# Token mixer in three stages: a third result buffer, other load queues and an earlier first tile in the Fourier middle stage

## The diff under test

A third buffer of results, mst2, lies over the place of UR4 to UR7, so group g waits for the stores of g - 3, and tile 4, the first that uses UR4, is loaded only when all stores have landed (at step 1). The loads of traw for group 4 and on are issued by ScalarE's queue, in three parts between its evacuations. The x1 of tiles 0 to 3 is loaded at the beginning of stage B, so that load_u of these tiles loads m_scr alone. Steps -3, -2 and -1 of SyncE come before the stores of groups 6, 9 and 11. VectorE makes the statistics of tiles 0 and 1 behind groups 9 and 13, ScalarE normalises tile 0 behind group 11. Ahead of the last group, TensorE transposes tile 0, and ScalarE and VectorE split it; the last group takes its pairs in the order 1, 2, 3, 0. Tile 1 is normalised behind the last group, and mlp_up of tile 0 waits only for the banks that it writes. All 16 groups are written out on VectorE and ScalarE, where 12 of them stood in a loop.

```diff
...
-        UR = [alloc(C, f"UR{k}", [P, B, D]) for k in range(8)]
+        UR = [alloc(C, f"UR{k}", [P, B, D]) for k in range(4)]
+        V = ExitStack()
+        mst2 = alloc(V, "mst2", [P, 4, B, D])
+        V.close()
+        UR += [alloc(C, f"UR{k}", [P, B, D]) for k in range(4, 8)]
         wth = alloc(C, "wth", [P, D], F32R)
...
-        mst += [alloc(C, "mst1", [P, 4, B, D])]
+        mst += [alloc(C, "mst1", [P, 4, B, D]), mst2]
         w1t = alloc(C, "w1t", [P, F], F32R)
...
-        m_out = [sem(f"m_out{s}") for s in range(2)]
+        m_out = [sem(f"m_out{s}") for s in range(3)]
+        x1_in = sem("x1_in")
...
+        def in_order(g):
+            return (1, 2, 3, 0) if g == NGB - 1 else (0, 1, 2, 3)
+        def part_t(g, part):
+            rows = traw[g % 4]
+            if part == 2:
+                return (rows[2:4].rearrange("p i b d -> p i (b d)"), t_scr[:, NT - 1, 4 * g:4 * g + 4, :])
+            return (rows[part:P:4].rearrange("p i b d -> p i (b d)"), t_scr[part, 0:NT - 1, 4 * g:4 * g + 4, :])
         up_bank = (2, 3, 4, 5, 2, 3)
...
             def store_b(g):
-                rows = mst[g % 2][:].rearrange("p i b d -> p i (b d)")
+                rows = mst[g % 3][:].rearrange("p i b d -> p i (b d)")
                 tiles = m_scr[2 * g:2 * g + 2].rearrange("t (i w a) x -> w a (t i) x", i=2, w=2)
-                out_b = m_out[g % 2]
+                out_b = m_out[g % 3]
                 sp.wait_ge(m_ready, 4 * g + 4)
...
                 sp.wait_ge(b_zero, g + 1)
-                load_t(g)
+                for part in range(3):
+                    into, rows = part_t(g, part)
+                    sp.dma_start(into, rows).then_inc(b_in[g], 16)
...
                 sp.dma_start(mbuf[:], m_scr[ds(n, 1)].rearrange("o p x -> p (o x)")).then_inc(m_in, 16)
+                if isinstance(n, int) and n < 4:
+                    sp.sem_inc(m_in, 64)
+                    return
                 wait(sp, y_out, 16 * (n - 5))
...
+            def load_x1(n):
+                for part, c in quarters(n):
+                    sp.dma_start(flat(tile(n))[part], x1_rows[c:c + 1, 0:32, :].rearrange("o a x -> a (o x)")
+                                 ).then_inc(x1_in, 16)
             def step_c(n, s):
+                if isinstance(n, int) and n == 1:
+                    for k in range(3):
+                        sp.wait_ge(m_out[k], stored(k, (NGB + 2 - k) // 3))
                 if live(n + 3):
...
-                if g == 10:
+                if g == 0:
+                    load_x1(0)
+                    load_x1(1)
+                if g == 1 or g == 2:
+                    load_x1(g + 1)
+                if g == 6:
                     for k in range(2):
...
                     step_c(-3, -3)
-                if g == 12:
+                if g == 9:
                     step_c(-2, -2)
+                if g == 11:
+                    step_c(-1, -1)
                 store_b(g)
-                if g + 4 < NGB:
-                    load_t(g + 4)
-            for k in range(2):
-                sp.wait_ge(m_out[k], stored(k, NGB // 2))
-            step_c(-1, -1)
             run_c(step_c, sp, 0)
...
-            def group_b(j, s):
-                for i in range(4):
-                    q = 16 * j + 4 * s + i
-                    dve.wait_ge(g_evac, q + 1)
-                    even = mst[s % 2][:, i, :, 1:L]
+            def group_b(g):
+                for k, i in enumerate(in_order(g)):
+                    dve.wait_ge(g_evac, 4 * g + k + 1)
+                    even = mst[g % 3][:, i, :, 1:L]
                     hpart = bank[2 * i + 1][:, 0:4 * L].rearrange("p (b l) -> p b l", b=B)[:, :, 1:L]
-                    dve.tensor_tensor(mst[s % 2][:, i, :, D - 1:L:-1], even, hpart, ALU.subtract)
+                    dve.tensor_tensor(mst[g % 3][:, i, :, D - 1:L:-1], even, hpart, ALU.subtract)
                     dve.tensor_tensor(even, even, hpart, ALU.add).then_inc(m_ready, 1)
-            def step_b(j):
-                for s in range(4):
-                    group_b(j, s)
-            with dve.Fori(0, 3) as j:
-                step_b(j)
...
+            def spread(n, s, k):
+                if k == 0:
+                    dve.wait_ge(u_ready, n + 1)
+                for b in (k, k + 1):
+                    dve.bn_stats(stats[:, b, :], tile(s)[:, b, :])
+            def variance(n):
+                dve.drain()
+                for b in range(B):
+                    dve.bn_aggr(mv[:, b, :], stats[:, b, :])
+                dve.drain()
+                wait(dve, un_ready, n)
+                dve.tensor_scalar(ve[:], mv[:, :, 1], 1e-6, None, ALU.add)
+                dve.tensor_scalar(shift_u[:], mv[:, :, 0], -1.0, None, ALU.mult)
+            def seed():
+                dve.drain()
+                dve.tensor_scalar(rstd[:].bitcast(I32), ve[:].bitcast(I32), -0.5, RSQRT_SEED,
+                                  ALU.mult, ALU.add).then_inc(seed_ready, 1)
+            def low_u(n):
+                dve.wait_ge(uh_ready, n + 1)
+                dve.tensor_tensor(ul1[:], bank[0][:], f32(uh1[:]), ALU.subtract)
+                dve.tensor_tensor(ul2[:], bank[1][:], f32(uh2[:]), ALU.subtract).then_inc(ul_ready, 1)
             def step_c(n, s):
...
-            group_b(3, 0)
-            step_c(-2, -2)
-            for s in range(1, 4):
-                group_b(3, s)
-            step_c(-1, -1)
+            for g in range(NGB):
+                if g == NGB - 1:
+                    low_u(0)
+                group_b(g)
+                if g in (9, 13):
+                    n = (9, 13).index(g)
+                    spread(n, n, 0)
+                    spread(n, n, 2)
+                    variance(n)
+                    seed()
             run_c(step_c, dve, 0)
...
                 if live(n + 3):
+                    if isinstance(n, int) and n < 1:
+                        pool.wait_ge(x1_in, 64 * (n + 4))
                     pool.wait_ge(m_in, 80 * (n + 4))
...
-            def group_b(j, s):
-                if not isinstance(j, int) or j or s > 1:
-                    act.wait_ge(m_out[s % 2], stored(s % 2, 2 * j + s // 2))
-                for i in range(4):
-                    act.wait_ge(g_ready, 16 * j + 4 * s + i + 1)
-                    act.activation(mst[s % 2][:, i, :, 0:L + 1],
+            def load_part(g, part):
+                act.wait_ge(g_ready, 4 * (g - 4) + 4)
+                into, rows = part_t(g, part)
+                act.dma_start(into, rows).then_inc(b_in[g % 4], 16)
+            def group_b(g):
+                if g > 2:
+                    act.wait_ge(m_out[g % 3], stored(g % 3, g // 3))
+                for k, i in enumerate(in_order(g)):
+                    act.wait_ge(g_ready, 4 * g + k + 1)
+                    act.activation(mst[g % 3][:, i, :, 0:L + 1],
                                    bank[2 * i][:, 0:4 * (L + 2)].rearrange("p (b l) -> p b l", b=B)[:, :, 0:L + 1],
...
-            def step_b(j):
-                for s in range(4):
-                    group_b(j, s)
+                    if 3 < g + 3 < NGB and g and k < 2:
+                        load_part(g + 3, k + 1)
+                    if k == 3 and g + 4 < NGB:
+                        load_part(g + 4, 0)
             act.wait_ge(cwl_ready, 5)
-            step_b(0)
-            with act.Fori(1, 3) as j:
-                step_b(j)
...
+            def normal_u(n, s):
+                act.wait_ge(rstd_ready, n + 1)
+                wait(act, ut_ready, n)
+                for b in range(B):
+                    last = act.activation(un[:, b, 0:D], tile(s)[:, b, :], ACT.Identity, bias=shift_u[:, b:b + 1],
+                                          scale=rstd[:, b:b + 1])
+                last.then_inc(un_ready, 1)
+            def twice_u(n):
+                act.wait_ge(un_ready, n + 1)
+                act.activation(un[:, :, D:D + D2], un[:, :, P:D], ACT.Copy).then_inc(un_twice, 1)
+            def high_u(n):
+                act.wait_ge(ut_ready, n + 1)
+                act.activation(uh1[:], bank[0][:], ACT.Copy)
+                act.activation(uh2[:], bank[1][:], ACT.Copy).then_inc(uh_ready, 1)
             def step_c(n, s):
...
-            for s in range(3):
-                group_b(3, s)
-            step_c(-2, -2)
-            group_b(3, 3)
-            step_c(-1, -1)
+            for g in range(NGB):
+                if g == NGB - 1:
+                    high_u(0)
+                group_b(g)
+                if g == 11:
+                    normal_u(0, 0)
+                    twice_u(0)
+            normal_u(1, 1)
             run_c(step_c, act, 0)
...
             for g in range(NGB):
+                if g == NGB - 1:
+                    pe.wait_ge(un_ready, 1)
+                    pe.wait_ge(m_ready, 4 * g - 3)
+                    transposed(un, 0)
+                    pe.wait_ge(un_twice, 1)
+                    transposed(un, 1).then_inc(ut_ready, 1)
```

(42 more changed lines are left out.)

## The program it belongs to

```python
x1 = dynamic_convolution(x, softmax(weight_gen))       # 7 taps, 8 heads
X = np.fft.fft(x1, axis=1)                             # 4224 tokens
X = np.fft.fft(X, axis=2)                              # 192 channels
u = x1 + np.real(X)
un = (u - mean(u)) / np.sqrt(var(u) + 1e-06)           # over the channels
x2 = u + np.maximum(un @ w_ch1, 0.0) @ w_ch2           # 192 -> 768 -> 192
theta = x2 @ w_theta
y = w_tok_r @ (x2 * cos(theta)) + w_tok_i @ (x2 * sin(theta))   # 4224 x 4224
u = x2 + y
out = u + np.maximum(u @ w_ch, 0.0)
```

## Where the time went without the edit

| what | value |
|---|---|
| time, median of 3 runs (lowest to highest) | 3136.47 us (3133.72 to 3140.15) |
| the profiled execution: its own time, its span | 3138.8 us, 3137.0 us |
| PE busy | 3036.3 us (97%) |
| DVE busy | 2445.6 us (78%) |
| ACT busy | 1322.6 us (42%) |
| POOL busy | 1639.4 us (52%) |
| stage B's products on PE (L1647 and L1649) | 55.3 us and 53.9 us, from about 326 to 417 us |
| 340 to 360 us: PE, DVE, ACT busy of 20 us | 20.00, 15.38, 7.48; DMA share 0.88, 321 GB/s |
| 380 to 400 us | 17.41, 11.66, 6.28; DMA share 0.90, 306 GB/s |
| 420 to 440 us | 15.45, 9.30, 7.42; DMA share 0.36, 114 GB/s; granted clock 0.83 |

### Profiler output for the unedited kernel

How to read it: one execution, slowest core, us unless ns; L and a number is a source line. 1 busy time by engine, 2 the same in 40 slices (tenths; PEclk the granted TensorE clock), 3 DMA queues, 4 the chain that set the end, 5 groups by cost and what they waited for, 6 DMA issues and landing times.

```text
span 3137.0 us, 56961 instructions
## 1 busy us (share of the span) xinstructions
PE 3036.3 (97%) x17530; PEld 2871.1 (92%) x17530; DVE 2445.6 (78%) x4263; ACT 1322.6 (42%) x2474; POOL 1639.4 (52%) x1537
## 2 busy tenths in 40 slices
PE   6888889999999999999999999999999999999999
PEld 4666569989989899999999999999999999999999
DVE  8888667767788887878878787877878787877776
ACT  2223346666666443334334343433433343333443
POOL 7898026666776554535445454545445454553221
PEclk9999999999999999999999999999999999999999
DMA  7776742322333665656666666666656566565442
GB/s 244 273 278 213 257 142 102 127 101 102 120 127 112 226 233 209 238 215 225 232 221 228 219 232 215 232 225 219 238 202 238 209 239 223 216 233 175 129 151 66
DMA packets 213485, 618.44 MB, mean 197 GB/s; under 512 B 20324, under 2 KB 61540, under 8 KB 211236
## 3 DMA queue, kind: packets, MB, share of 16 engines
q1 hardware_dynamic: 203892, 603.58, 54.8%
q10 hardware_dynamic: 9440, 12.98, 1.4%
HBM read 399.82 MB, written 216.66 MB: 197 GB/s over the span
## 4 chain that ended last, share of the span: by engine, by line
PE 83%; POOLq 6%; DVE 4%; issue 3%; ACT 1%; POOL 1%; DVEq 1%; DMA 1%; ACTq 0%; SPq 0%
PE banks L1733 63%; PE banks L1567 10%; POOLq L1144 6%; PE banks L1671 4%; PE banks L1673 2%; PE banks L1657 1%; PE banks L1647 1%; PE banks L1649 1%; POOL head L1142 1%; PE banks L1810 1%; DVE hl L866 1%; DVE angle L880 1%; ACT un L1428 0%; DMA m_scr<-mst 0%; DVE wl L892 0%
## 5 line engine op out<-in xcount | busy, mean ns | idle before, releaser
L1733 PE MATMUL banks<-zh,wh 128*128 128x384 f32 x3828 | 1287.3, 336 | 7.4 <-DVE rbuf L948 3.7
L1733 PE MATMUL banks<-zh,wl 128*128 128x384 f32 x3828 | 1280.6, 335 | 0.0
L1733 PE MATMUL banks<-zl,wh 128*128 128x384 f32 x3828 | 1280.3, 334 | 0.0
L948 DVE TENSOR_TENSOR rbuf<-rbuf,banks 128x384 f32<-128x384 f32 x1161 | 642.0, 553 | 307.6 <-PE banks L1733 271.7
L1733 PEld LDWEIGHTS banks<-zh,wh 128*128 128x128 f32 x3828 | 719.8, 188 | 9.5 <-issue 5.1
L1733 PEld LDWEIGHTS banks<-zl,wh 128*128 128x128 f32 x3828 | 720.0, 188 | 0.0
L1733 PEld LDWEIGHTS banks<-zh,wl 128*128 128x128 f32 x3828 | 719.4, 188 | 0.0
L1177 POOL TENSOR_TENSOR wsum<-wraw 128x384 f32<-128x384 f32 x176 | 179.1, 1017 | 1015.7 <-DVE wl L892 883.3
L1385 ACT ACTIVATE wh<-wsum 128x384 fp32r<-128x384 f32 x704 | 370.8, 527 | 718.7 <-PE banks L1733 701.7
L1385 ACT ACTIVATE wh<-wraw 128x384 fp32r<-128x384 f32 x528 | 278.5, 528 | 504.2 <-PE banks L1733 502.7
L892 DVE TENSOR_TENSOR wl<-wsum,wh 128x384 fp32r<-128x384 f32 x664 | 444.3, 669 | 32.1 <-ACT wh L1385 3.2
(11 more groups left out here) (149 smaller groups left out, 4279.6 us busy)
## 6 DMA issues: line engine op xcount, KB each, us to landing
wraw<-w_pairs SPq DMA_DIRECT2D x176, 768.0 KB, 6.9
rbuf<-y_scr SPq DMA_DIRECT2D x175, 768.0 KB, 5.8
y_scr<-rbuf SPq DMA_DIRECT2D x159, 768.0 KB, 4.0
xin<-x_pad SPq DMA_DIRECT2D x22, 1728.0 KB, 8.5
z_scr<-zsc SPq DMA_DIRECT2D x33, 768.0 KB, 4.2
zraw<-z_scr SPq DMA_DIRECT2D x33, 768.0 KB, 7.5
x_scr<-x1s SPq DMA_DIRECT2D x22, 576.0 KB, 3.1
mbuf<-m_scr SPq DMA_DIRECT2D x33, 384.0 KB, 3.2
```

The lines of the kernel that those rows point to most:

```text
L948: dve.tensor_tensor(part, part, dst(k, i), ALU.add).then_inc(r_done, 1)
L1733: last = pe.matmul(dst, l[w][:, q, :], r[par][:, operand, q, :], start=starts and q == 0 and t == 0, stop=q == 2 and t == 2, skip_group_ch ...
```

## On the chip

New time over old: 0.9959, so close to no change.

The changed kernel takes 3124.75 us, median of 6 runs (3122.96 to 3128.96); the kernel before took 3138.41 us over 6 runs in the same comparison. The ratio is 0.9959 with a 95% interval of 0.9946 to 0.9971, a gain of 13 us (9 to 17 us). The profiled execution took 3125.28 us, and its span is 3123.4 us, against 3137.0 us before.

What follows compares the result with a forecast made beforehand. TensorE was taken to bound the kernel, with the DMA engines nearly as full. The terms 4.4 + 3.8 + 3 = 11.2 us, less 1 us for ScalarE, led to a forecast of 3126 us, range 3121 to 3132 us.

Steps and rivals of the forecast that it cites:

- Store waits in the middle stage: Middle stage: the third result buffer removes TensorE's 2.6 us wait and some 1.8 us of half clock, 4.4 us.
- The hand-over: From the middle stage's last product to the first mlp_down: 3.8 us from tile 0 made ahead, about 3 us behind it.
- making tile 0 ahead of the last group: Between middle stage and MLP: the 5.0 us gap goes, tile 0's transposes cost about 1.2 us in the stream, 3.8 us won.
- the term of 3 us: First mlp_up to first mlp_down, 13.4 us: about 3 us of cold clock and VectorE held behind tile 2 should go.
- One microsecond taken off for ScalarE: Deduction of 1 us from the 11.2 us sum, because ScalarE now issues loads between evacuations.
- The way to the other side: Middle stage: early loads crowd the DMA engines, TensorE waits for traw at half clock, 3143 us; chance of slower 0.04.

## Looking back

### Why the forecast was right, and which terms were off

The forecast was 3126 us, by 10 us of gain in three terms, taken from 3136.47 us; the kernel takes 3124.75 us, 13 us less than before (9 to 17 us by the interval). That the two times lie 1.3 us apart is in part luck: the kernel before measured 3138.41 us in the comparison, 2 us more than the forecast started from, and the gain was 3 us larger. The direction, the places and the range held; the sum was 3 us short, one term was under-sized, and the gain of the hand-over was split wrongly between the parts of the change.

**The main cause** is that TensorE no longer idles, nor falls to half its clock, at two places of one stretch. In the middle stage and the hand-over to the MLP, from the first Fourier product to the first product of mlp_down, the profile shows 94.7 us in place of 109.4 us. Of these 14.7 us, 5.9 lie in the middle stage and 8.8 in the hand-over, with the transposes of tile 0 (0.9 us) charged to the latter. Each part was also measured without the other: the third buffer in the kernel before gained 5.6 us (3 to 8.5 us), and the changed kernel with two buffers and with its loads back on SyncE's queue, whose middle stage is as long as before and whose hand-over is 8.7 us, gained 9 us (5 to 13 us).

**Store waits in the middle stage: right.** The forecast gave 4.4 us to the third result buffer, from the one wait of 2.6 us that reached TensorE and 1.8 us of half clock behind it, though ScalarE's waits for stores added up to 17.8 us. With the third buffer put into the kernel before (and its groups written out, which showed no gain in the kernel just named), the time was 3132.6 us, a gain of 5.6 us, and TensorE's wait was gone. In the changed kernel the products of the stage took 85.1 us without the transposes, against 90.9 us, and up to 1.3 us of that is the clock, which rose one pair sooner in the profile after.

**The hand-over: right in its mechanism, under-sized, and split wrongly between the parts.** The forecast won 3.8 us by making tile 0 ahead of the last group, and 3 us by a warm clock and an earlier tile 2; the hand-over shrank from 18.4 us to 8.7 us and 0.9 us of transposes, which is 8.8 us and not 6.8 us. Of the missing 2 us, 0.8 lie ahead of the first mlp_up, where 4.6 us were won and not 3.8 us: the transposes cost 0.9 us in the stream, and mlp_up's start overlaps the last product of the stage. The rest lies behind it: before, products of mlp_up started 0.43 us apart for about eleven of them and TensorE then waited 2.8 us for hl, the low part of the MLP's hidden values, which VectorE makes; after, they start 0.23 us apart and it waits 0.98 us in all. From the first mlp_up to the first mlp_down it was 13.45 us and is 9.2 us, so the term of 3 us was 4.3 us.

The other error is whose gain it is. With tile 0 put back behind the last group and all else as changed, the kernel took 3128.0 us: 3 us were lost, and the hand-over was 12.4 us, already 6.0 us shorter than before. The reason is on VectorE. In the kernel before, 2.1 us of tile 1's statistics stood in front of VectorE's part of tile 0's split (ul), and those of tile 2 between the parts of hl. With those tiles loaded early, VectorE finished ul sooner, TensorE's gap was 2.6 us and not 3.4 us, and its products came back at the full clock. That clock is some 2.4 us of the 6.0 us and may be chance: a gap of the same 2.6 us in the middle stage of the kernel before had ended at the half clock. The other way round, with tile 0 ahead but tile 2 loaded behind all stores, the kernel took 3134.9 us: 9 us of the 13 us were lost. In its profile 7.6 us of that lie in the hand-over, since VectorE waited 7.6 us for tile 2's sum, in front of the hl that TensorE needed, and TensorE idled 6.2 us and came back at half its clock. An earlier start of tile 0 is worth little unless the tiles that its consumers touch in between are early as well.

The products of mlp_up, of 512 columns, started 0.43 us apart at a granted clock of 0.50 (422 to 426 us in the kernel before) and 0.23 us apart at 1.00. The Trainium skill, "TensorE: Matmul & The Clock Gate", section "Wait — 56ns, not 53.3ns?", states 426.7 ns from start to start for 512 columns at 1.2 GHz and 215.7 ns at 2.4 GHz. This case's traces agree on the slow level and are some 6% above the fast one; here the measured 0.23 us decides.

**One microsecond taken off for ScalarE, which issues the loads: not shown with three buffers; where a cost is shown, it lies in the stores.** With the loads back on SyncE's queue and three buffers kept, the kernel took 3122.0 us, which can't be told from 3124.75 us by the intervals, and ScalarE waited 1.3 us for stores. With three buffers and the loads on ScalarE's queue it waited 8.0 us in the changed kernel's profile, where TensorE had no wait for mst, but 17.5 and 18.4 us in two other profiles (tile 2 late, tile 0 put back), where TensorE waited for mst for 1.2 and 1.1 us. With only two buffers the queue decides: 3137.4 us with the loads on ScalarE's queue, the same as before the change, against 3128.2 us with them on SyncE's. The profiles show that the stores free their buffer later in the first case: from a group's first store to the evacuation that waits for it, 6.9 to 10.3 us pass (7.7 us on average), and 5.05 to 7.8 us (6.4 us) in the second, where the loads are issued behind the stores. The longest, 10.3 us, is the first group's; it made TensorE idle for 3.1 us and come back at half its clock. The forecast had not seen that this part works against the stores, and that the third buffer also pays for it: it is worth 13 us with the loads on ScalarE's queue, 6 us with them on SyncE's (3128.2 us against 3122.0 us), and 5.6 us in the kernel before.

The Trainium skill, "DMA: Bandwidth & Descriptors", section "Issuing engines are not separate DMA queues", says that DMAs begun by different engines run on the same 16 DMA engines and interleave. The later landings, 7.7 us on average against 6.4 us, agree with it. That interleaving is the mechanism is an inference from them: the two runs differ in the queue and so also in the moment at which each load of traw, and x1 behind it, is issued, and these were not tried apart.

**The way to the other side did not happen.** The forecast feared that early loads of x1 would crowd the DMA engines until TensorE waited for traw, for 3143 us. Their share rose to 0.97 from 340 to 360 us at 349 GB/s, and TensorE was busy for 20.00 of those 20 us. Nor did every wait bring the half clock, as that way had it: of TensorE's waits in the middle stage over all profiles, 19 of 0.2 to 1.2 us left a granted clock of 1.00.

**What stays open.** Whether the early x1 by itself, rather than the early loads from m_scr, has a share in the hand-over's 6 us was not tried. The 3.2 us by which the rest of the kernel was longer in the changed kernel's profile (2704.9 us against 2701.8 us) is within the spread of that part over eight profiles, 2700.8 to 2705.2 us.

### What to carry to other kernels

Price a buffer by the waits that reach the bounding engine and by the half clock behind those that bring it, not by the sum of the waits of the engine in between: 17.8 us of ScalarE's waits were worth about 5 us. When a tile is started earlier at the border of two stages, follow each in-order engine through the statements that stand between the tile's own, for one late neighbour (tile 2 here) takes back most of the gain: 7.6 of 8.8 us in the hand-over. And before loads are moved to a second queue, ask what they will run beside: stores that a buffer waits for landed in 7 to 10 us instead of 5 to 8.

### What was not expected of the hardware

Stores issued by one queue, with loads issued meanwhile by another, freed the evacuation that waited for them 6.9 to 10.3 us after the first was issued; with the loads behind them on the same queue it was 5.05 to 7.8 us. With two result buffers that was a matter of 9 us of the kernel's time (3137.4 us against 3128.2 us).

Two gaps of the same length ended differently. In the middle stage of the kernel before, TensorE idled 2.59 us and came back at half its clock, a product taking 1.20 us where 0.66 us is the pace (timeline):

```profile
399.25 1.20 PE L1647 MATMUL banks<-traw,fall 128*128 128x392 f32 x2 [2.59 <-DVE mst L843]
```

With tile 0 put back behind the last group it idled 2.59 us at the hand-over and came back with products 0.23 us apart, the full clock. After 3.12 us (two buffers, loads on ScalarE's queue), 3.43 us (the kernel before), 3.44 us (the third buffer in the kernel before) and 6.23 us (tile 2 late) it came back at the half; after 19 waits of 0.2 to 1.2 us in the middle stage, at the full clock. So a gap of 2.6 us has an uncertain price, with or without about 2 us behind it, and a single profile does not settle which.
